# Moving seven zero fills of a scratch tensor behind the weight load of the third expert, all on SyncE's queue

## What was changed

ScalarE issues no fills any more. SyncE issues the fill of expert 0, waits for the scatters, issues the weight load of the third expert, and only then the fills of experts 1 to 7. The tile loads on ScalarE keep their waits.

```diff
             sp.wait_ge(s.fill_rows_ok, 1)
             fill(0, s.fill_in)
-            for e in range(1, E // 2):
-                fill(e, s.fills_in)
             for c in range(XT):
                 sp.wait_ge(s.x_out[c], 16 * B // 2)
             load_raw(2, True)
+            for e in range(1, E):
+                fill(e, s.fills_in)
             sp.wait_ge(s.placed, 3)
...
-            def fill(e):
-
-                row = act.value_load(fill_row[0:1, e:e + 1], min_val=0, max_val=(E + 1) * REG - P)
-                act.dma_start(x_sorted[bass.ds(row, P), :], zeros[:, :]).then_inc(s.fills_in, 16)
-
-            act.wait_ge(s.fill_rows_ok, 1)
-            for e in range(E // 2, E):
-                fill(e)
             for c in range(XT):
                 act.wait_ge(s.x_out[c], 16 * B // 2)
             act.wait_ge(s.fill_in, 16)
```

## What the kernel has to compute

```python
def reference(...):
    y = attention(r, k, v, w, u)            # B, H, S, D = 4, 8, 768, 48
    x = y.transpose(0, 2, 1, 3).reshape(3072, 384)
    # expert stage: 8 experts, w1 384 x 1024, w2 1024 x 384
    expert_idx = np.argmax(x @ w_gate, axis=1)
    gate_w = softmax(x @ w_gate)[arange, expert_idx]
    for e in range(8):
        mask = expert_idx == e
        out[mask] = gate_w[mask, None] * (np.maximum(x[mask] @ w1[e], 0.0) @ w2[e])
    # dense stage: w_in 384 x 2048, w_out 2048 x 384
    h = out @ w_in
    return np.where(h > 0.0, h, np.exp(np.minimum(h, 0.0)) - 1.0) @ w_out
```

## Where the time went without the edit

| what | before |
|---|---|
| time, median of 3 (lowest to highest) | 894.58 us (892.59 to 895.04) |
| time of the profiled execution | 892.59 us |
| its span | 890.9 us |
| TensorE matmul busy | 858.1 us, 96% |
| TensorE's share of the chain that ended last | 80% |
| VectorE / ScalarE / GpSimd busy | 408.3 / 246.7 / 401.0 us |
| `w_raw` for one expert | 4 transfers of 768.0 KB from SyncE's queue |
| `xg` (one tile) | 193.0 KB from ScalarE's queue, median 3.0 us to landing |
| queues of the page | q1 holds SyncE's transfers (59.80 MB), q10 ScalarE's (13.83 MB), q0 GpSimd's scatters (9.46 MB) |

### One profiled run, no edit

How to read it: one execution, slowest core, us unless ns; L and a number is a source line. 1 busy time by engine, 2 the same in 40 slices (tenths; PEclk the granted TensorE clock), 3 DMA queues, 4 the chain that set the end, 5 groups by cost and what they waited for, 6 DMA issues and landing times.

```text
span 890.9 us, 17035 instructions
## 1 busy us (share of the span) xinstructions
PE 858.1 (96%) x5339; PEld 779.5 (87%) x5339; DVE 408.3 (46%) x822; ACT 246.7 (28%) x513; POOL 401.0 (45%) x287
## 2 busy tenths in 40 slices
PE   5999997799999999999999999999999999999996
PEld 5988987688998998998988999999899998999995
DVE  7888886435543535444335553333333332233221
ACT  3333332022221221221223433332223232332231
POOL 7777885026753736446201333423422532423424
PEclk9999999799999999999999999999999999999998
DMA  6978984714444334255111000100100100000000
GB/s 184 242 230 244 259 253 137 249 36 128 175 152 143 115 108 136 89 185 188 44 54 54 18 19 1 54 19 1 46 27 0 44 27 0 35 0 0 36 2 36
DMA packets 48992, 83.98 MB, mean 94 GB/s; under 512 B 6816, under 2 KB 27040, under 8 KB 48544
## 3 DMA queue, kind: packets, MB, share of 16 engines
q1 hardware_dynamic: 35232, 59.80, 22.3%
q10 hardware_dynamic: 10624, 13.83, 4.8%
q0 software_dynamic: 3072, 9.46, 2.9%
HBM read 65.92 MB, written 17.15 MB: 93 GB/s over the span
## 4 chain that ended last, share of the span: by engine, by line
PE 80%; issue 11%; POOL 3%; DVE 2%; DMA 2%; SPq 1%; POOLq 0%; another core or an unknown queue 0%; ACT 0%; DVEq 0%; ACTq 0%
PE bank L1374 10%; PE bank L1376 10%; PE bank L1375 10%; PE bank L1452 5%; PE bank L1453 5%; PE bank L1454 5%; PE bank L1471 5%; PE bank L1472 5%; PE bank L1473 5%; PE bank L1399 3%; PE bank L1252 3%; PE bank L1297 2%; PE bank L1286 2%; PE bank L1311 2%; PE bank L1263 2%
## 5 line engine op out<-in xcount | busy, mean ns | idle before, releaser
L631 POOL TENSOR_TENSOR glo<-gf,ghi 128x512 fp32r<-128x512 f32 x96 | 124.0, 1292 | 303.1 <-ACT ghi L1195 303.0
L979 DVE TENSOR_SCALAR he<-he 128x512 f32<-128x512 f32 x96 | 41.0, 427 | 240.1 <-ACT he L1213 240.0
L1213 ACT ACTIVATE he<-bank 128x512 f32<-128x512 f32 x96 | 57.4, 598 | 252.6 <-PE bank L1454 252.6
L1471 PE MATMUL bank<-wout_hi,ghi 128*128 128x384 f32 x376 | 126.5, 336 | 0.3 <-issue 0.3
L1472 PE MATMUL bank<-wout_lo,ghi 128*128 128x384 f32 x376 | 126.2, 336 | 0.0
L1473 PE MATMUL bank<-wout_hi,glo 128*128 128x384 f32 x376 | 126.2, 336 | 0.0
L1452 PE MATMUL bank<-x2hi,win_hi 128*128 128x512 f32 x288 | 115.0, 399 | 0.0
L1453 PE MATMUL bank<-x2lo,win_hi 128*128 128x512 f32 x288 | 113.5, 394 | 0.0
L1454 PE MATMUL bank<-x2hi,win_lo 128*128 128x512 f32 x288 | 113.3, 393 | 0.0
L1374 PE MATMUL bank<-w_sb,hThi 128*128 x248 | 85.7, 345 | 1.2 <-issue 1.2
L1376 PE MATMUL bank<-w_sb,hTlo 128*128 x248 | 83.2, 335 | 0.0
(11 more groups left out here) (183 smaller groups left out, 1509.3 us busy)
## 6 DMA issues: line engine op xcount, KB each, us to landing
w_raw_up<-w SPq DMA_DIRECT2D x12, 768.0 KB, 6.5
w_raw_down<-w SPq DMA_DIRECT2D x12, 768.0 KB, 7.0
w_raw<-w SPq DMA_DIRECT2D x24, 256.0 KB
xg<-x_sorted ACTq DMA_DIRECT2D x31, 193.0 KB, 3.0
y_rows<-ye ACTq DMA_DIRECT2D x31, 192.5 KB, 2.5
k_in<-kT SPq DMA_DIRECT2D x48, 96.0 KB
r_in<-rT SPq DMA_DIRECT2D x48, 96.0 KB
kn_in<-kn SPq DMA_DIRECT2D x24, 192.0 KB
```

The lines of the kernel that those rows point to most:

```text
L631: pool.tensor_tensor(glo[f % GS][:, :], gf[f % 2][:, :], ghi[f % GS][:, :].bitcast(F32), ALU.subtract).then_inc(s.g_lo, 1)
L1213: act.activation(he[f % 2][:, :], bank[1 + f % 2][:, :], ACT.Exp).then_inc(s.exp_done, 1)
L1471: pe.matmul(to, ghi[f % GS][:, rows], wout_hi[:, f, :], start=(f == 0), stop=False)
```

## A guess before measuring

From tile 1 of the expert stage on, TensorE (96% busy) was taken to bound the kernel. Tile 1's delay of 3.3 us after hiding plus 0.9 us of low clock made 4.2 us: 898.8 us, range 895.6 to 901.0.

## Measured

The edit cost 0.53% of the run time.

The changed kernel takes 898.98 us (median of 5, 897.53 to 899.07) against 894.29 us before (median of 5, 892.59 to 895.04): slower by 4.7 us, ratio 1.0053 with a 95% interval of 1.0040 to 1.0066.

A forecast was written before the change was run, and what follows sets the result against it.

The forecast's parts named there:

- the order on the queue alone: SyncE's queue: fills 1 to 7 stand behind 3.1 MB of weights, so tile 1 waits for them; forecast 4.2 us lost.
- The last scatter would land 1.3 us sooner: Last scatter, before tile 0's load: one fill beside it instead of eight, so some 1.3 us sooner, a gain not kept.
- the wait for tile 1: Expert stage, ahead of tile 1: TensorE was to idle some 4 us.
- The fills would land near 179.4 us: SyncE's queue: weights end near 175.5 us, then seven fills (1.35 MB) at 347 GB/s add 3.9 us.
- Tile 1 would be there near 182 us: Tile 1's load starts only after the fills and lands after 2.3 to 3 us; its transposes move by 3.8 us.
- 0.5 us would be hidden behind the relu: After tile 1's transposes: the hidden rows' relu is done by then, hiding some 0.5 of 3.8 us, leaving 3.3 us.
- Half of a low-clock start: After TensorE's idle time: nine products at 0.43 instead of 0.23 us cost up to 1.8 us; half counted, 0.9 us.
- Nothing later gives it back: From tile 1 to the end, TensorE 96% busy: the 4.2 us lost is not recovered.
- The alternative: SyncE's queue serves fills beside the weights, landing before 174 us; tile 1 in time, sooner scatter kept, 893.3 us.
- the wait: Tile 1's transposes, which began at 178.24 us before, start later by 3.8 us.

## Review

### Why the prediction was right

The prediction said slower, 898.8 us, which was 4.2 us over the 894.58 us then known for the kernel before; measured were 898.98 us, 4.7 us over 894.29. Its mechanism was that the fills of experts 1 to 7, on SyncE's queue behind 3.1 MB of weights, land too late for tile 1, and that nothing later gives the delay back. That is what happened; what it didn't see is that the weights delay tile 1 in either order.

**The main cause.** Tile 1 of the expert stage came too late: TensorE waited 7.38 us for it, its transposes began 22.67 us after the last scatter was issued instead of 18.00, and the hidden rows' transposes of tile 1, from which on TensorE doesn't wait again for over 200 us, came 4.90 us later. Two things together did this. The fills were issued only once the scatters had landed, and the 3.1 MB of weights stood in tile 1's way. Three other kernels take them apart:

- With all fills issued ahead of the wait for the scatters, and all by SyncE, the kernel took 893.2 us beside 894.5 us for the kernel before. Tile 1's transposes began 17.15 us after the last scatter's issue, although its load ran beside the weights and took 6.50 us. So as long as the fills go out early, the kernel loses nothing by the weights beside tile 1's load, nor by the single issuer, which the change brings too.
- With the fills behind that wait but the weights held back until tile 1 was transposed, it took 895.7 us beside 894.7 us: a ratio of 1.0012 instead of 1.0053. Tile 1's transposes then began 16.05 us after the last scatter's issue, sooner than in the kernel before. So late fills alone don't delay tile 1 either.
- With the fills behind that wait and ahead of the weights it took 897.7 us beside 894.5 us (1.0033). So the order on the queue alone, which the prediction named as the cause, accounts for 1.8 us by the two ratios, and their intervals overlap. Turned round, the weights run beside tile 1's load and stretch it from 2.42 to 6.67 us.

One question is left untested: behind the wait for the scatters SyncE needed 8 us to issue the seven fills. In the changed kernel this should hardly count, as the DMA engines still moved 312 GB/s of weights and fills in the half microsecond up to 175.5, and the last fill landed at 177.05 us. In the last two kernels of the list the issues were what set the landing, and none was run there with the fills shared between SyncE and ScalarE.

**Point by point, on the clock that starts at the last scatter's issue.**

- *The last scatter would land 1.3 us sooner without the seven fills beside it.* It took 2.79 us instead of 4.56: 1.8 us. Tile 0's load was shorter too (4.4 us instead of 5.39), so its transposes came 2.7 us sooner (7.43 instead of 10.17 us). The gain was lost in the wait for tile 1, as predicted; that wait was 7.4 us and not some 4, because it grows by both.
- *The fills would land near 179.4 us on the clock of the kernel before, 19.2 us after the scatter's issue.* The last landed at 177.05 us, 19.2 us after 157.83. That it hit exactly is luck in part: the weights landed 14.5 us after the scatter's issue instead of the forecast 15.3, the last fill 4.7 us behind them instead of 3.9. Two more executions with the same order on the queue, which differ only in matmuls put into TensorE's idle time, had it at 20.05 and 19.13 us.
- *Tile 1 would be there near 182 us (21.8).* It was transposed at 22.67. The step that was left out is the 0.98 us between the last fill's landing and the issue of tile 1's load (177.05 to 178.03), in which ScalarE's queue wakes and reads the row number. The transposes moved by 4.7 us, not 3.8.
- *0.5 us would be hidden behind the relu.* It was 0.8. With TensorE kept busy by 37 matmuls whose result nobody reads until 0.7 us before tile 1 came, so that it ran at the full clock, it took 6.06 us from tile 1's transposes to tile 2's; in the kernel before it took 6.86, with short waits for the relu and ahead of the next product in between.
- *Half of a low-clock start, 0.9 us, would be added.* It was 1.0: the same stretch took 7.08 us in the changed kernel. The granted clock was 0.50, 1.2 GHz, from 180.5 to 184.0 us, after 7.4 us of idle time. Transposes of tile 1 took 0.90 us and those of the hidden rows 1.91, and the first three products stepped in 0.43, 0.43 and 0.36 us. The forecast came to its size by products alone: it counted nine slow ones for tile 0, where the trace of the kernel before has eight, and took half without a reason. Against the kernel with the 37 matmuls the first product came 0.4 us later behind tile 1's transposes, a part that the forecast left out, and the products took 0.6 us longer.
- *Nothing later gives it back.* From the last scatter's issue to the end, 735.3 us against 730.7, which is 4.6 of the 4.9 us.

The alternative, fills served beside the weights and a time of 893.3 us, did not occur: on one queue the fills landed behind the weights. Transfers of two queues do share: with all fills early on SyncE, tile 1's load was issued at 171.18 us, after the last of the weights (170.79), and landed by 177.7, while the engines went on with the weights at 375 to 391 GB/s until 180:

```profile
176.00:177.00 1.00, 0.00 (x0) 0.00 (x0) 0.00 (x0) 0.00 (x0) 0.00 (x0) 0.67 1.05 383
177.00:178.00 1.00, 0.27 (x2) 0.27 (x3) 0.00 (x0) 0.00 (x0) 0.00 (x0) 0.50 1.05 387
178.00:179.00 1.00, 1.00 (x6) 1.00 (x6) 0.00 (x0) 0.33 (x1) 0.00 (x0) 0.50 1.06 391
179.00:180.00 1.00, 1.00 (x8) 0.99 (x6) 0.63 (x2) 0.30 (x2) 0.00 (x0) 0.50 1.02 375
```

(Stretches of that kernel: start and end, us, busy us and instructions of TensorE, its weight loads, VectorE, ScalarE and GpSimd, then the granted clock, the DMA share and GB/s.) The Trainium skill, DMA: Bandwidth & Descriptors, section "Queues, rings and completion order", says that each DMA engine takes one queue's descriptors in order and alternates between queues by packets. The traces agree with what this leads to: in the changed kernel the weights had landed by 172.3 us and the seven fills came behind them, while tile 1's load on the other queue came beside them. The same page's section "Issuing engines are not separate DMA queues" says that issuing from several engines saves only time on the issuing sequencer; the 893.2 us with SyncE alone at the old place agree. On the clock, the Trainium skill, TensorE: Matmul & The Clock Gate, Part 1, says that the gate follows how busy TensorE has been; the granted clock of 0.50 behind 7.4 us of idle time, and of 1.00 where the 37 matmuls had filled it, agree with it.

The terms, in order: the wait 4.7 us (forecast 3.8), hidden 0.8 (0.5), low clock 1.0 (0.9), so 4.9 us at the hidden rows instead of 4.2. The term that was too small is the wait, by the 0.98 us ahead of the load's issue. The time itself came out only 0.2 us off because the median of the kernel before fell by 0.3 us with two more runs and because 0.3 us were gone again by the end; that closeness is luck, the sign and the size of the loss are not.

What stays open is where the 1.4 us come from that the kernel with all fills early on SyncE gains over the kernel before (893.2 against 894.5 us), as its profiled execution doesn't show them.

### What to carry to other kernels

A transfer that others wait for should be issued as soon as its inputs are known; idle time at the first tiles is lost when the engine behind them is busy to the end. Moving it behind a wait and behind a bulk load adds both to its landing. Turning the order round may only move the bulk load beside the next small transfer, as it did here. Count the whole chain, bytes ahead on the same queue, bytes beside it on the others, and the issue of whatever waits for it.

### What the runs showed of the hardware

- A tile of 193 KB landed in 2.35 to 2.42 us with the DMA engines free and in 5.7 to 6.67 us beside 3.1 MB of weights on another queue. It was issued after the weights all three times (the kernel before, that with all fills early on SyncE, that with the fills ahead of the weights), and in the second it landed at 177.7 us, some 3 us ahead of the last weights.
- Fills whose row is read from a table followed each other on SyncE's queue by 1.09 to 1.71 us, 8 us for seven, twice the 3.9 us that their bytes would need at 347 GB/s (an estimate from the rate beside the last scatter in the kernel before). With the fills ahead of the weights this was what set their landing: the scatters were in at 165.31 us, the last fill went out at 173.29 and landed 2.69 us later.
- With 28 matmuls in TensorE's idle time (6.4 us of work, then 3.4 us idle) the transposes of tile 1 took 0.90 us, and the granted clock from 184.7 to 191 us was 0.53 on average. With 37 (8.4 us of work, then 0.7 us idle) they took 0.55 us at a granted clock of 1.00.
- What a start at the low clock cost differed: from tile 1's transposes to tile 2's it took 7.08 to 8.13 us in six traces with such a start, and 6.06 us in the one that kept the full clock.
